# Token routing of a mixture of experts rebuilt on one core: thresholds as rows, one code per token, one rank product

**Profile.** How to read it: one execution, slowest core, us unless ns; L and a number is a source line. 1 busy time by engine, 2 the same in 40 slices (tenths; PEclk the granted TensorE clock), 3 DMA queues, 4 the chain that set the end, 5 groups by cost and what they waited for, 6 DMA issues and landing times.

```text
span 934.1 us, 19342 instructions
## 1 busy us (share of the span) xinstructions
PE 864.8 (93%) x7228; PEld 779.5 (83%) x7228; DVE 646.3 (69%) x1820; ACT 329.2 (35%) x1041; POOL 143.7 (15%) x182
## 2 busy tenths in 40 slices
PE   7899999982199999999999999999999999999996
PEld 6688788772188899899999989998898999999995
DVE  4456757557878987887877766677778877775432
ACT  2655867753044233124214211431242142143111
POOL 4643645420100020011011001100110110020001
PEclk9569989995579999999999999999999999999998
DMA  7657662115344341212123020203122130230000
GB/s 163 149 113 170 137 160 57 36 41 148 123 130 146 91 117 59 92 49 98 58 67 114 1 91 27 92 34 91 52 91 88 35 114 2 91 120 28 1 1 34
DMA packets 122629, 77.29 MB, mean 83 GB/s; under 512 B 64232, under 2 KB 105192, under 8 KB 122536
## 3 DMA queue, kind: packets, MB, share of 16 engines
q1 hardware_dynamic: 119368, 65.83, 25.5%
q0 software_dynamic: 3168, 10.23, 3.5%
HBM read 66.59 MB, written 9.44 MB: 81 GB/s over the span
## 4 chain that ended last, share of the span: by engine, by line
PE 80%; DVE 10%; ACT 3%; issue 2%; SPq 2%; DMA 2%; POOL 0%; DVEq 0%; ACTq 0%; POOLq 0%
PE banks L937 20%; PE banks L938 19%; PE banks L939 19%; PE banks L307 2%; PE banks L955 2%; PE banks L270 2%; ACT prob L527 2%; SPq L201 2%; PE banks L359 2%; PE banks L258 2%; DVE onehot L1198 2%; PE banks L942 1%; PE banks L330 1%; PE banks L943 1%; PE banks L981 1%
## 5 line engine op out<-in xcount | busy, mean ns | idle before, releaser
L1481 ACT CAST hid<-act 128x256 fp32r<-128x256 f32 (+1 forms) x128 | 55.5, 434 | 322.6 <-DVE act L1304 322.6
L937 PE MATMUL banks<-xy,win 128*128 128x256 f32 (+1 forms) x448 | 133.7, 298 | 0.6 <-DVE act L1304 0.6
L939 PE MATMUL banks<-xy,win 128*128 128x256 f32 (+1 forms) x448 | 132.7, 296 | 0.0
L938 PE MATMUL banks<-xy,win 128*128 128x256 f32 (+1 forms) x448 | 132.6, 296 | 0.0
L1302 DVE TENSOR_SCALAR neg<-banks,alph 128x256 f32<-128x256 f32 (+1 forms) x128 | 66.2, 517 | 89.0 <-PE banks L939 74.0
L937 PE MATMUL banks<-wout,hid 128*128 128x512 f32 x288 | 116.2, 403 | 0.3 <-DVE hid L1310 0.3
L938 PE MATMUL banks<-wout,hid 128*128 128x512 f32 x288 | 113.4, 394 | 0.0
L939 PE MATMUL banks<-wout,hid 128*128 128x512 f32 x288 | 112.8, 392 | 0.0
L1516 POOL DMA_INDIRECT rows<-x_rows,id_new x24 | 23.1, 963 | 498.6 <-DVE id_new L1269 493.7
L527 ACT ACTIVATE prob<-banks,nbias 96x102 f32<-96x102 f32 (+1 forms) x256 | 85.6, 350 | 14.6 <-DVE nbias L444 8.0
L937 PEld LDWEIGHTS banks<-xy,win 128*128 128x128 f32 x448 | 85.2, 190 | 5.1 <-DVE act L1304 0.9
(11 more groups left out here) (204 smaller groups left out, 1929.7 us busy)
## 6 DMA issues: line engine op xcount, KB each, us to landing
raw<-in_moe_w SPq DMA_DIRECT2D x128, 256.0 KB, 3.4
qn<-in_q SPq DMA_DIRECT2D x48, 96.0 KB, 2.5
kn<-in_k SPq DMA_DIRECT2D x48, 96.0 KB, 2.4
vn<-in_v SPq DMA_DIRECT2D x4, 1152.0 KB
x_rows<-xs SPq DMA_DIRECT2D x24, 192.0 KB, 2.3
raw<-in_moe_w_in SPq DMA_DIRECT2D x16, 256.0 KB, 3.0
raw<-in_moe_w_out SPq DMA_DIRECT2D x16, 256.0 KB, 3.5
vw<-in_v SPq DMA_DIRECT2D x16, 204.0 KB
```

Source lines behind the costliest of these rows:

```text
L937: nc.tensor.matmul(out_ap, a_hi, b_hi, start=start, stop=False)
L938: nc.tensor.matmul(out_ap, a_lo, b_hi, start=False, stop=False)
L939: return nc.tensor.matmul(out_ap, a_hi, b_lo, start=False, stop=stop)
L1481: nc.scalar.copy(hid[:, (FC + j) % 3, 0, 0:CHUNK[k]], act[:, j % 2, 0:CHUNK[k]]).then_inc(h_hi, 1)
```

**Starting point.**

- Median of 3 runs: 935.58 us (927.85 to 952.1)
- Profiled execution: its own time: 935.78 us
- Profiled execution: its span: 934.1 us
- TensorE busy: 864.8 us (93%)
- VectorE busy: 646.3 us (69%)
- Granted TensorE clock, mean: 0.941
- 215 to 257 us of the span: TensorE busy, VectorE busy, granted clock: 7.64 of 42 us, 34.44 us, 0.50
- 270 to 700 us: TensorE busy, VectorE busy, granted clock: 426.3 of 430 us, 331.3 us, 1.00
- 700 to 934 us: TensorE busy, VectorE busy, granted clock: 224.34 of 234 us, 146.56 us, 0.99
- `neg`, the first VectorE operation of a step of the second half of a pass (L1302): 128 times, mean 517 ns

**Reference program.**

```python
def _moe_ref(x, w_gate, w1, w2):
    N, D = x.shape                       # 2304, 512
    E = w_gate.shape[1]                  # 8
    cap = N // E
    logits = x @ w_gate
    order = np.argsort(-logits.flatten())
    assigned = -np.ones(N, dtype=np.int64)
    counts = np.zeros(E, dtype=np.int64)
    for idx in order:
        tok, e = (int(idx) // E, int(idx) % E)
        if assigned[tok] >= 0 or counts[e] >= cap:
            continue
        assigned[tok] = e
        counts[e] += 1
    out = np.zeros((N, D), dtype=np.float32)
    for e in range(E):
        mask = assigned == e
        h = np.maximum(x[mask] @ w1[e], 0.0)
        out[mask] = h @ w2[e]
    return out

def _moe2_ref(x, w_in, w_out, alpha):    # w_in 512 x 2048
    h = x @ w_in
    g = np.maximum(h, 0.0) + alpha * np.minimum(h, 0.0)
    return g @ w_out
```

**Patch.** The counting product now loads the comparison (128 columns of it, with the thresholds as rows of the result) and streams the token's choice, 8 columns wide. The counts, the room and the verdict are then 32 x 8 or 64 x 8, and the reach is a maximum over 8 experts. Each digit's place is worked out behind the comparison instead of ahead of it. The totals by expert are not counted by another product over all tokens but chosen from the last digit's counts, by a mask of rows. Each token has one code for its expert in place of 8 flags. One product ranks both the tied and the certain members. The one-hot product starts when the first half of its operand is there, and the id comes out of one reduction. Only one resident unit of weights (before: two) follows each of the six comparisons of routing 0, and four more follow after that routing. The new constants are made on GpSimd in the same place as the old.

The diff, cut to its core (removed lines of the later pieces, buffer lists and counters are left out):

```diff
     PLACES += [2 * FIRST + p for p in [2 * s for s in range(DELAY)] + list(range(2 * DELAY, 2 * FC2))
                + [2 * s + 1 for s in range(FC2, SECOND)]]
-    ROUTE = [(0, 0, 1)]
+    ROUTE = [(0, 0, 2)]
     for i in range(1, 2 * LEVELS):
-        ROUTE.append((i, 0, 1 if i % 2 else 2))
-    ROUTE += [(2 * LEVELS, 0, 2), (2 * LEVELS + 1, 0, 3), (2 * LEVELS + 1, 1, 2), (2 * LEVELS + 2, 0, 2),
-              (2 * LEVELS + 2, 1, 2), (2 * LEVELS + 2, 2, 1), (2 * LEVELS + 3, 0, 2), (2 * LEVELS + 3, 1, 1),
-              (2 * LEVELS + 3, 2, 2), (2 * LEVELS + 3, 3, 2), (PIECES, 0, 1)]
+        ROUTE.append((i, 0, 2 if i % 2 else 3))
+    ROUTE += [(2 * LEVELS, 0, 2), (2 * LEVELS + 1, 0, 2), (2 * LEVELS + 2, 0, 1), (2 * LEVELS + 2, 1, 1),
+              (2 * LEVELS + 2, 2, 2), (PIECES, 0, 1)]
     PREPARE = 5
     ASKS = {i: max(p for q, p, _ in ROUTE if q == i) for i in range(PIECES)}
-    ASKS[2 * LEVELS + 2] = 1
     dve_parts, pe_piece, at = {}, {}, 0
     for i, part, length in ROUTE:
         if i > 0:
...
-    DVE_UNIT = {2 * m: (2 * m, 2 * m + 1) for m in range(LEVELS)}
-    SOON = 2 * len(DVE_UNIT)
+    DVE_UNIT = {2 * m: m for m in range(LEVELS)}
+    SOON = 10
     FIRST_UNITS = [(None, n) for n in range(SOON)] + [(0, n) for n in range(AHEAD)]
...
     def pe_route(e, k, i):
-        e.wait_ge(asked, k * PIECES + i + 1)
+        if i == PIECES - 1:
+            e.wait_ge(half_matched, k + 1)
+        else:
+            e.wait_ge(asked, k * PIECES + i + 1)
         if i < 2 * LEVELS:
             radix = RADIX[i // 2]
             if i % 2 == 0:
                 for t in range(NT):
-                    last = nc.tensor.matmul(pR[:, 0:radix], choice_all[:, t * E:t * E + T], at_least[i // 2][:, t, :],
+                    last = nc.tensor.matmul(pR[:, COUNTED:COUNTED + E], flat_onehot[:, t * radix:t * radix + T], choice[:, t, :],
                                             start=(t == 0), stop=(t == NT - 1))
             else:
-                last = nc.tensor.matmul(pR[0:T, 0:radix], f["ones"][:], enough[:, 0:radix], start=True, stop=True)
+                last = nc.tensor.matmul(pR[:, REACHED:REACHED + E], f["ones"][:], reached[:, int(radix == J), :], start=True, stop=True)
         elif i == 2 * LEVELS:
-            last = nc.tensor.matmul(pR[0:T, 0:NT * 2 * E], f["ones"][:], choice2[:].rearrange("p t c -> p (t c)"),
-                                    start=True, stop=True)
+            nc.tensor.matmul(pR[:, MASKED_AT:MASKED_AT + E], f["ones"][:], masked[:, 0, :], start=True, stop=False)
+            nc.tensor.matmul(pR[:, MASKED_AT:MASKED_AT + E], f["ones"][:], masked[:, 1, :], start=False, stop=True)
+            last = nc.tensor.matmul(pR[:, MASKED_AT + E:MASKED_AT + 2 * E], f["ones"][:], masked[:, 2, :], start=True, stop=True)
         elif i < PIECES - 1:
-            last = nc.tensor.matmul(pR[0:T, 0:1], f["before"][:], rowsum[:], start=True, stop=True)
+            last = nc.tensor.matmul(pR[:, RANKED:RANKED + 2], f["before"][:], upto[:, :, NT - 1], start=True, stop=True)
         else:
             for t in range(NT):
-                last = nc.tensor.matmul(pR[0:SLOTS, 0:2 * JT], onehot[:, t, :], ids[:, t].rearrange("p a b -> p (a b)"),
+                if t == NT // 2:
+                    e.wait_ge(asked, k * PIECES + i + 1)
+                last = nc.tensor.matmul(pR[0:SLOTS, NAMED:NAMED + 2 * JT], onehot[:, t, :], ids[:, t].rearrange("p a b -> p (a b)"),
                                         start=(t == 0), stop=(t == NT - 1))
         last.then_inc(answered, 1)
...
+                do(v.tensor_tensor(open_l[:], logits[:], bc(penalty[:], 1, per_token), ALU.add))
+            do(v.tensor_reduce(best[:], open_l[:] if k > 0 else logits[:], AX.X, ALU.max))
         elif part == 1:
-            do(v.tensor_tensor(pick[:], open_l[:], bc(best[:], 2, per_token), ALU.is_equal))
+            do(v.tensor_tensor(pick[:], open_l[:] if k > 0 else logits[:], bc(best[:], 2, per_token), ALU.is_equal))
             do(v.tensor_tensor(pick[:], pick[:], bc(f["first_wins"][:], 1, per_token), ALU.mult))
             do(v.tensor_reduce(pick_n[:], pick[:], AX.X, ALU.max))
...
+            do(v.tensor_tensor(code[:], pick_n[:], free[:], ALU.mult))
+            do(v.tensor_tensor(choice[:], bc(code[:], 2, per_token), bc(f["first_wins"][:], 1, per_token), ALU.is_equal))
...
             bits = best[:].bitcast(I32)
...
                     same = [m for m in range(l, LEVELS) if set(RADIX[l:m + 1]) == {RADIX[l]}]
-                    do(v.tensor_scalar(digits[:, l:same[-1] + 1, :], digits[:, l:same[-1] + 1, :], float(RADIX[l]), None,
-                                       ALU.add), wait=False)
-            do(v.tensor_copy(place[:, 0, :], digits[:, 0, :]))
+                    do(v.tensor_scalar(digits[:, l:same[-1] + 1, :], digits[:, l:same[-1] + 1, :], float(RADIX[l]), 1.0 / RADIX[l],
+                                       ALU.add, ALU.mult))
     def dve_route(e, k, i, part=0):
...
-                if l > 0:
-                    do(v.tensor_scalar(any_v[:, 0:above], pR[0:T, 0:above], 0.0, None, ALU.is_gt, ALU.add, accum_out=reach[:]))
-                    do(v.tensor_scalar(here, place[:, (l - 1) % 2, :], reach[:], float(radix), ALU.subtract, ALU.mult))
-                    do(v.tensor_tensor(here, here, digits[:, l, :], ALU.add))
                 each = [T, NT, radix]
-                ask(v.tensor_tensor(at_least[l], bc(here, 2, each), bc(f["digit_at"][:, 0:radix], 1, each), ALU.is_ge))
+                if l == 0:
+                    ask(v.tensor_tensor(at_least[0], bc(digits[:, 0, :], 2, each), bc(f["digit_at"][:, 0:radix], 1, each), ALU.is_ge))
+                    do(v.tensor_tensor(wide[:, 1, :], digits[:, 0, :], digits[:, 1, :], ALU.add))
+                else:
+                    do(v.tensor_reduce(reach[:], pR[:, REACHED:REACHED + E], AX.X, ALU.max))
+                    ask(v.scalar_tensor_tensor(at_least[l], bc(f["digit_part"][radix][:], 1, each), reach[:],
+                                               bc(wide[:, l % 2, :], 2, each), ALU.add, ALU.is_le))
+                    do(v.tensor_scalar(here[:], wide[:, l % 2, :], reach[:], float(radix), ALU.subtract, ALU.mult))
+                    if l < LEVELS - 1:
+                        do(v.tensor_tensor(wide[:, 1 - l % 2, :], here[:], digits[:, l + 1, :], ALU.add))
             else:
-                ask(v.tensor_scalar(enough[0:E, 0:radix], pR[0:E, 0:radix], cap8[:], None, ALU.is_ge))
+                enough = reached[0:radix, int(radix == J), :]
+                ins = v.tensor_tensor(enough, pR[0:radix, COUNTED:COUNTED + E], room[0:radix, :], ALU.is_ge)
+                if l < LEVELS - 1:
+                    ask(ins)
+                else:
+                    do(ins, wait=False)
+                    ask(v.tensor_copy(counted[0:radix, :], pR[0:radix, COUNTED:COUNTED + E]))
+                    e.wait_ge(asked, k * PIECES + i + 1)
+                    do(v.tensor_copy(counts[0:radix, 0, :], counted[0:radix, :]), wait=False)
+                    do(v.tensor_tensor(counts[0:radix, 2, :], enough, f["first_wins"][0:radix, :], ALU.mult))
+                    do(v.tensor_tensor(counts[0:radix, 1, :], counted[0:radix, :], counts[0:radix, 0, :], ALU.subtract))
         elif i == 2 * LEVELS:
...
+            rows_of = RADIX[LEVELS - 1]
+            do(v.tensor_reduce(reach[:], pR[:, REACHED:REACHED + E], AX.X, ALU.max))
+            ask(v.scalar_tensor_tensor(masked[0:rows_of], f["row_at"][0:rows_of], reach[0:rows_of, :], counts[0:rows_of],
+                                       ALU.is_equal, ALU.mult))
+            do(v.tensor_scalar(tie[:], here[:], reach[:], -1.0, ALU.subtract, ALU.is_equal), wait=False)
+            do(v.scalar_tensor_tensor(crossed[:], here[:], reach[:], code[:], ALU.is_ge, ALU.mult))
+            do(v.tensor_tensor(home[:], home[:], crossed[:], ALU.add))
+        elif i == 2 * LEVELS + 1:
+            do(v.tensor_reduce(fullest[:], pR[:, MASKED_AT + E:MASKED_AT + 2 * E], AX.X, ALU.max))
+            do(v.scalar_tensor_tensor(marks[:, 1, :], code[:], fullest[:], tie[:], ALU.is_equal, ALU.mult), wait=False)
+            do(v.tensor_tensor(need[:], room[:], pR[:, MASKED_AT:MASKED_AT + E], ALU.subtract), wait=False)
+            do(v.tensor_scalar(marks[:, 0, :], home[:], fullest[:], None, ALU.is_equal))
+            ask(v.tensor_tensor_scan(upto[:].rearrange("p a t -> p (a t)"), f["segment"][:].rearrange("p a t -> p (a t)"),
+                                     marks[:].rearrange("p a t -> p (a t)"), 0.0, ALU.mult, ALU.add))
             wait(e, expert_read, k)
...
+            v.tensor_scalar(expert_i[:], fullest[:], -1.0, float(E), ALU.mult, ALU.add).then_inc(expert_known, 1)
+            do(v.tensor_scalar(behind[:], home[:], fullest[:], float(LEFT[k]), ALU.is_equal, ALU.subtract), wait=False)
+            do(v.tensor_scalar(chosen[:], f["first_wins"][:], fullest[:], BIG, ALU.is_equal, ALU.mult), wait=False)
```

(105 more changed lines are left out.)

84 lines of the change are left out of this document (18 added, 66 removed).

**Outcome.** Run time went down by 0.58%.

The changed kernel ran in 933.15 us (median of 20, 924.1 to 1055.39), the kernel before in 942.01 us (median of 20, 927.85 to 978.0). The ratio is 0.9942 with an interval of 0.9918 to 0.9965: 0.6% faster. Two more comparisons of the same two kernels on other occasions gave 0.9928 (0.9881 to 0.9975) and 0.9975 (0.9927 to 1.0023). The comparisons leave out executions in the slower state; medians do not.

The account below looks back on a forecast made before the run. TensorE was taken as the bound after routing 0, busy 426.3 of 430 us, with routing 0 an exposed VectorE and TensorE chain. 935.6 - 8.7 (routing 0) - 3.2 (hidden, net) = 923.7 us; predicted 923.5 us, range 914 to 931.

Parts of the forecast that it names:

- Routing 0: Exposed chain of VectorE and TensorE before the passes: what leaves the chain leaves the span, together 8.7 us less.
- The three parts: In routing 0: six digits give 4.0 us, last count to expert 1.4 us, expert to ids 3.3 us.
- The four deferred units fit the wait for the gather: After routing 0: the four weight units moved behind the ids, 2.4 us, fit the wait for the gather.
- The narrower counting product: In seven passes: radix-64 counting products save (1.14 - 0.66) / 2 us each at the doubled clock, 3.4 us for 14.
- The narrower verdict and total products: In the hidden routings of seven passes: narrower verdict and total products save about 0.8 us.
- The waits that were to go: In the passes: of 3.7 us of waits for comparisons and verdicts, wider spacing may remove 2.5 us.
- Crowding of VectorE: In the passes: late parts put more VectorE work in three successive steps, taken as 3.5 us of new TensorE stalls.

Follow-up runs that it names:

- the three repairs: Changed kernel with first counting product one place earlier, ids' product one place later, weight loads from the fifteenth held until the first gather landed: median 930.2 us, ratio 0.986.

**Why the prediction was wrong.**

The forecast was 923.5 us, 12 us under the kernel before, in a range of 914 to 931. Measured were 933.15 us and a gain of 0.6%, about 5.5 us. The direction was right, the size twice too large. The forecast was made of two gains, 8.7 us in routing 0 and 3.2 us in the passes, and of a gather that was to cost nothing more.

**Main cause.** Routing 0 gained what was forecast, and more than half was given back elsewhere, mostly in the passes, where the forecast had a gain. In the profiles routing 0 went from 38.7 to 29.3 us, but the eight passes take 675.5 us in place of 672.6 us: 2.9 us lost where 3.2 us were to be gained. New waits of TensorE did it. With the first counting product alone moved back one place the passes took 673.1 us, with the product of the ids alone one place later 673.4 us, and with both, and the loads held off the gather, 671.0 us. The rest is the gather: from the ids to the first product it is 11.1 us in place of 8.9 us. Of 9.3 us gained that leaves 4.2 us. The runs with one change put back have one profile each, but the stretches of one kernel repeat within 0.6 us.

**Routing 0: right.** Forecast were 8.7 us less, measured 9.3 us. The three parts were 4.0 + 1.4 + 3.3 us by forecast and, from the timelines, 4.5 + 1.5 + 3.4 us.

**"The four deferred units fit the wait for the gather": failed, 2.2 us.** They fit VectorE's time, and that was all that was priced. But the weight buffers are a ring: a load waits until the low half of the unit eight earlier is made. Deferred units held their successors' loads until the moment of the gather, and six loads of 256 KB ran beside it. The gather landed in 5.9 us in place of 2.8 us. With the loads held back until the gather had landed, from ids to first product took 8.4 us. With the units deferred in the kernel before, and nothing else changed, it took 11.4 us. With the units put back between the digits of the changed kernel it still took 10.2 us, because the shorter routing also brings the gather nearer to the loads that the known expert releases. The Trainium skill, page "DMA: Bandwidth & Descriptors", section "Rules for kernel authors", says that transfers issued from SP, ACT and GpSimd all run on the same 16 DMA engines and interleave; this trace agrees (loads issued by SyncE and gathers issued by GpSimd slow down together, from 2.7 to 5.7 us and from 2.8 to 5.9 us).

**The narrower counting product: mis-sized, 3.4 us forecast, about 1.0 us measured.** The forecast halved the difference of two rows taken at 1.2 GHz, 1.14 us for 18 matrix products of 64 columns and 0.66 us for 18 of 32. But the narrow row does not halve: in the passes, at 2.4 GHz, it is 0.61 us, while the wide one falls to 0.70 us. From its start to the next product, the 18 take 0.53 us at 64 columns and 0.46 us at 32 and at 8, from the timelines of TensorE, first before, then after:

```profile
453.28 0.70 PE L955 MATMUL banks<-onehot,choice 128*128 128x64 bf16 x18
453.81 0.60 PE L946 MATMUL banks<-xy,win 128*128 128x256 f32 x3
```

```profile
464.70 0.60 PE L959 MATMUL banks<-choice,onehot 128*128 128x8 bf16 x18
465.16 0.36 PE L938 MATMUL banks<-xy,win 128*128 128x256 f32 x1
```

From start to start that is 25 ns for one of 8 columns and 29.5 ns for one of 64: 0.07 us a product, 14 products, 1.0 us. The Trainium skill, page "TensorE: Matmul & The Clock Gate", section "Wait — 56ns, not 53.3ns?", states that the distance between starts never falls below about 25 ns however few the columns are; the trace agrees.

**The narrower verdict and total products, 0.8 us forecast: about 0.7 us.** A verdict product costs the same before and after, 0.12 us with the return to the large products; the saving is the one rank product that is gone from each routing.

**The waits that were to go, 2.5 us: they went, and others came.** The waits for the radix-64 comparison (0.35 us each in six of the passes) disappeared. Those for the verdict (0.38 us) were at the start of the second half, where TensorE must wait for `act` anyway: that wait, 0.36 us, now falls after another piece of the routing. And at the start of each of passes 1 to 6 a wait of 0.4 to 0.5 us for the low half of w1s came to light, which the first counting product had covered. With that product alone moved back one place pass 2 fell from 78.03 to 77.54 us. Nothing in the forecast stood for this: it counted what the pieces cost and not what they cover. This term, put at nothing, is 2.4 us over all passes, as much as the counting products fell short by.

**Crowding of VectorE, 3.5 us: about the right size, at a narrower place.** The forecast saw stalls of TensorE from dense VectorE work late in the routing. The product of the ids, entered on its first half, waits 0.5 to 0.6 us for the second half in passes 1, 2, 4, 5 and 6, not at all in pass 3, and 1.4 us in pass 0, where resident weights are made as well: 4.0 us in all. With that product alone one place later pass 2 took 77.67 us in place of 78.03 us. That it came near 3.5 us is partly luck: the forecast saw dense steps of VectorE, and not a product of TensorE that is begun on half of its operand.

**The sum.** Pass 2 grew by 0.48 us. Read from the starts in its timelines, 0.14 us went with the narrower counts, 0.35 us with the wait for a comparison and about 0.1 us with the rank product; 0.50 us came with the wait for the second half and 0.47 us with the wait for w1s. That is 0.4 us of the 0.48. With the three repairs the kernel took 930.2 us in the median, ratio 0.986 to the kernel before, where the changed kernel beside it had 0.9975.

**What stays open.** The time of the attention moved between 203 and 235 us in thirteen profiles with the part of it at 1.2 GHz, 27 to 106 us before the last such stretch. Whether the changed constants or clears at the start shift that part was not tried, and its scatter is the likely reason why ratios that should agree (0.9942, 0.9928, 0.9975) have intervals 0.5 to 1% wide. The base matters too: the three executions before the forecast had a median of 935.58 us, the twenty beside the changed kernel 942.01 us.

**What to carry to other kernels.**

When small work is woven between large products on an engine that works in order, its pieces also cover waits. Before moving one, look at what the engine would do at that moment without it, and move it in one place at a time. A piece that starts on half its data needs the other half at hand before it is done, or it holds the engine.

When work is deferred on one engine, follow its release: which buffer it frees, which load that starts, and what that load will run beside. And price a small operation by its spacing at the clock at which it will run, not by scaling a row from the other clock: 18 products of 32 columns took 0.66 us at 1.2 GHz and 0.61 us at 2.4 GHz.

**What the runs showed of the hardware.**

- From start to start, a bf16 product of 8 or 32 columns took 25 ns at 2.4 GHz and one of 64 columns 29.5 ns. At 1.2 GHz it was 27 ns at 8 and at 32 columns and 53 ns at 64: the 17 steps between 18 starts are the whole row less its last product, (0.64 - 0.19) / 17 and (1.14 - 0.23) / 17. So going from 64 columns to 8 saved 26 ns a product at the lower clock and 4.5 ns at the upper one, and going from 32 to 8 saved nothing at either.
- Each visit of a bf16 product between fp32r products costs about 0.08 us beyond its own starts: behind it the first fp32r product of 256 columns holds the engine for 0.20 us in place of 0.12 us, whether the visit is one matrix product or eighteen.
- The attention, with 27 to 106 us of it at 1.2 GHz, ended up to 31.5 us apart from profile to profile (203.3 to 234.8 us), while pass 2 repeated within 0.03 us in the three profiles of the changed kernel (78.01 to 78.04).
